# Mixture-of-experts units that add their rows to the output by an accumulating scatter

### What is the reference?

```python
x = moe_in @ w_in;  x = (x * np.cos(x)) @ w_out            # rows y, 2304 x 512
logits = x @ w_gate
noisy = logits + np.log1p(np.exp(x @ w_noise)) * noise
top2 = np.argpartition(-noisy, 2, axis=1)[:, :2]
top2_w = softmax of the two noisy logits                    # from their difference
for e in range(8):
    for k in range(2):
        mask = top2[:, k] == e
        h = np.maximum(x[mask] @ w1[e], 0.0)
        out[mask] += top2_w[mask, k, None] * (h @ w2[e])
```

### Which lines change?

Rows of y are stored whole (512 values, then 16 copies of the difference; the row grows from 528 to 640 values) by one transfer a tile. The order that the four-piece gather needs is put into the columns of w_out and the rows of the gate weights when they are loaded or rounded, and into expert 0's first weights, so the weights of experts 1 to 7 are loaded in whole parts. The units no longer gather sums from `out`: VectorE only scales a block, and the scatter adds to `out` in memory. The difference of a row is no longer part of a piece; five small gathers a unit fetch it (64 bytes a row). The three reordering copies of the first unit move behind the last tile of expert 0 on VectorE, and the transposes that read them move one part later on TensorE.

```diff
-PIECE_W = P + 4
-ROW = QUAD * PIECE_W
+DIFF = 16
+ROW = (QUAD + 1) * P
...
             def store_y(i):
-                for b in range(TB):
-                    rows = ybuf[bass.ds(i * TT + b * P, P), :].rearrange("p (a w) -> p a w", a=QUAD)
-                    sp.dma_start(rows[:, :, 0:P], y_sb[:, b, :].rearrange("p (a w) -> p a w", a=QUAD)
-                                 ).then_inc(y_stored, 16)
+                rows = ybuf[bass.ds(i * TT, TT), :].rearrange("(b p) d -> p b d", p=P)
+                sp.dma_start(rows[:, :, 0:DM], y_sb[:]).then_inc(y_stored, 16)
...
             def load_weights(e):
                 for n in range(QUANTA):
                     sp.wait_ge(w_lo, QUANTA * (e - 1) + n + 1)
-                    if n < 2:
-                        load_spread(e, n, n, raw_in[n])
-                    else:
-                        load_part(e, n)
+                    load_part(e, n)
...
             pe.wait_ge(x_lo, last + 2)
+            second_product(last, range(0, 3))
             first_unit_x((0, 1))
-            second_product(last, range(0, 4))
+            second_product(last, range(3, 6))
             first_unit_x((2,))
-            second_product(last, range(4, FC2))
+            second_product(last, range(6, FC2))
...
+            def unit_exps(u):
+                act.wait_ge(u_din, 16 * UB * u + 16 * UB)
+                nc.scalar.activation(u_w[:, bass.ds(UB * u, UB)], u_diff[:, :, 0], ACT.Exp).then_inc(u_wexp, 1)
...
             def unit_finish(u, j):
                 b = j % UB_A
-                dve.wait_ge(u_wstep, 8 * u + 4 * (j // UB_A) + 4)
+                dve.wait_ge(u_wstep, 4 * u + 4)
                 dve.wait_ge(u_l2, UB * u + j + 1)
-                dve.wait_ge(u_sum[b], 16 * buffer_uses(u, j))
-                nc.vector.scalar_tensor_tensor(out=u_acc[b][0:R], in0=psO2[b][0:R], scalar=u_w[0:R, bass.ds(UB * u + j, 1)],
-                                               in1=u_acc[b][0:R], op0=ALU.mult, op1=ALU.add).then_inc(u_done, 1)
+                if j < UB_A:
+                    dve.wait_ge(u_clear, u + 1)
+                else:
+                    dve.wait_ge(u_sent[b], 16 * buffer_uses(u, j) - 16)
+                nc.vector.tensor_scalar(u_acc[b][0:R], psO2[b][0:R], u_w[0:R, bass.ds(UB * u + j, 1)], None, ALU.mult
+                                        ).then_inc(u_done, 1)
...
-            for j in gathered(0):
-                order_rows(j)
 
             dve.wait_ge(plan_done, PLANNED)
             last = last_tile(dve)
             with dve.Fori(EARLY, last + 1) as g:
                 low_x(g + 1)
                 finish(g - 1)
                 low_h(g)
+            for j in gathered(0):
+                order_rows(j)
             unit_low_x(0, 0)
             finish(last)
...
-            def unit_sums(u, j):
+            def unit_diffs():
+                for j in range(UB):
+                    pool.sem_inc(dma_turn, 1)
+                    nc.gpsimd.indirect_dma_start(u_diff[:, j, :], None, ydiffs, bass.IndirectOffsetOnAxis(idx_d[:, j:j + 1], 0),
+                                                 bounds_check=most_diffs, oob_is_err=False).then_inc(u_din, 16)
 
             def unit_scatter(u, j):
                 pool.wait_ge(u_done, UB * u + j + 3)
                 pool.sem_inc(dma_turn, 1)
                 nc.gpsimd.indirect_dma_start(out, bass.IndirectOffsetOnAxis(idx_out[:, j:j + 1], 0), u_acc[j % UB_A], None,
-                                             bounds_check=most, oob_is_err=False).then_inc(u_sent, 16)
+                                             bounds_check=most, oob_is_err=False, compute_op=ALU.add
+                                             ).then_inc(u_sent[j % UB_A], 16)
 
             def unit(u):
...
                 pool.wait_ge(u_ix, steps + 1)
-                for j in gathered(0):
-                    unit_sums(u, j)
-                pool.wait_ge(u_read, UB * u + UB)
+                pool.wait_ge(u_turned, UB * u + UB - UB_A)
                 unit_indices(0, next_col, steps + 2)
                 for j in gathered(0):
                     unit_pieces(j, idx_ua, j)
                 for j in summed(0):
                     unit_scatter(u, j)
-                pool.wait_ge(u_sent, 16 * UB * u + 16 * (UB_A - 1))
-                for j in summed(0):
-                    unit_sums(u, j + UB_A)
-                pool.wait_ge(u_read, UB * u + UB + UB_A)
+                pool.wait_ge(u_turned, UB * u + UB)
+                pool.wait_ge(u_wexp, u + 1)
                 unit_indices(1, next_col, steps + 3)
                 for j in gathered(1):
                     unit_pieces(j, idx_ub, j - UB_A)
+                unit_diffs()
                 for j in summed(1):
                     unit_scatter(u, j)
-                pool.wait_ge(u_sent, 16 * UB * u + 16 * UB)
+                for b in range(UB_A):
+                    pool.wait_ge(u_sent[b], 16 * buffer_uses(u, b + UB_A if b < UB - UB_A else b))
+                pool.sem_inc(u_clear, 1)
                 pool.sem_inc(dma_turn, 1)
```

More of the change, by code:

```diff
@@ L67 @@
 WE = DC * F2 + FC2 * DM
-STORED = 16 * TB
 PLACE_BITS = WE.bit_length() - 1
@@ L217, in program @@
         assert 4 * FC2 * UA <= g2_at - x2_at and g2_at + 4 * FC2 * UA <= y_at + 4 * DM
-        u_row = at(raw_at + 4 * 2 * QW, "u_row", [P, UB_A, QUAD, PIECE_W])
+        u_whole = at(raw_at + 4 * 2 * QW, "u_whole", [P, UB_A, ROW])
+        u_row = at(raw_at + 4 * 2 * QW, "u_row", [P, UB_A, QUAD, P])
         u_x = [at(raw_at + 4 * (3 * QW + n * DC * UA), f"ux_{m}", [P, DC, UA], F32R) for n, m in enumerate(("hi", "lo"))]
@@ L255, in program @@
         topi = sb("topi", [P, TB, 8], U32)
-        diff = sb("diff", [P, TB, ROW - DM])
+        diff = sb("diff", [P, TB, DIFF])
         expert = sb("expert", [P, 2, TB])
@@ L273, in program @@
         e_div = sb("e_div", [P, 1])
-        u_w = sb("u_w", [P, UB * (UNITS_MAX + 1)])
-        u_div = sb("u_div", [P, UB_A])
+        after_gate = wgn[:].rearrange("p c e -> p (c e)")
+        u_w, after_gate = after_gate[:, 0:UB * (UNITS_MAX + 1)], after_gate[:, UB * (UNITS_MAX + 1):]
+        u_diff, after_gate = after_gate[:, 0:UB * DIFF].rearrange("p (j w) -> p j w", w=DIFF), after_gate[:, UB * DIFF:]
+        u_div, after_gate = after_gate[:, 0:UB], after_gate[:, UB:].bitcast(I32)
+        diff_idx, idx_d = after_gate[:, 0:UCOL], after_gate[:, UCOL:UCOL + UB]
         idx_ua = sb("idx_ua", [P, QUAD, UB_A], I32)
@@ L379, in program @@
         u_in = [sem(f"u_in{i}") for i in range(UB_A)]
-        u_tx = sem("u_tx"); u_ordered = sem("u_ordered"); u_xhi = sem("u_xhi"); u_xlo = sem("u_xlo"); u_read = sem("u_read")
+        u_tx = sem("u_tx"); u_ordered = sem("u_ordered"); u_xhi = sem("u_xhi"); u_xlo = sem("u_xlo"); u_din = sem("u_din"); u_wexp = sem("u_wexp")
         u_l1 = sem("u_l1"); u_hhi = sem("u_hhi"); u_hlo = sem("u_hlo"); u_l2 = sem("u_l2")
-        u_sum = [sem(f"u_sum{i}") for i in range(UB_A)]
-        u_wstep = sem("u_wstep"); u_done = sem("u_done"); u_sent = sem("u_sent"); u_ix = sem("u_ix")
+        u_sent = [sem(f"u_sent{i}") for i in range(UB_A)]
+        u_wstep = sem("u_wstep"); u_done = sem("u_done"); u_clear = sem("u_clear"); u_ix = sem("u_ix")
         u_turned = sem("u_turned"); named = sem("named"); spread = sem("spread"); pieces_known = sem("pieces_known")
@@ L462, in inputs, with by_piece, by_chunk @@
             return [(j, slice(a, b), slice(block_at[j] + a, block_at[j] + b)) for j, a, b in parts]
+        def by_piece(row):
+            return row.rearrange("p (a c i) -> p a c i", a=QUAD, c=DC)
+        def by_chunk(row):
+            return row.rearrange("p (c a i) -> p a c i", a=QUAD, c=DC)
         def y_of_act(i):
@@ L468, in raw_loads @@
         def raw_loads(k, uses):
-            return 16 * min(uses, 1) + (16 * (QUAD if k < 2 else 1) if uses == 2 else 0)
+            return (16 * QUAD if k < 2 else 16) * min(uses, 1) + (16 if uses == 2 else 0)
         def uraw_loads(e, k):
-            return 16 * (QUAD + 1) * (e - 1) + 16 * (QUAD if k < 2 else QUAD + 1)
+            return 32 * (e - 1) + (16 if k < 2 else 32)
         def half_of(k, half):
@@ L482, in _ @@
         def _(sp):
-            sp.sem_inc(y_stored, STORED)
-            sp.sem_inc(d_stored, STORED)
+            sp.sem_inc(y_stored, 16)
+            sp.sem_inc(d_stored, 16)
             def load_v(b, g):
@@ L560, in _ @@
             for n, w in enumerate((w_gate, w_noise)):
-                sp.dma_start(wgn[:, :, n * E:(n + 1) * E], w.rearrange("(c p) e -> p c e", p=P)
-                             ).then_inc(wg_loaded, 16)
+                for c_ in range(DC):
+                    sp.dma_start(wgn[P // QUAD * c_:P // QUAD * (c_ + 1), :, n * E:(n + 1) * E],
+                                 w[P * c_:P * (c_ + 1), :].rearrange("(a i) e -> i a e", a=QUAD)).then_inc(wg_loaded, 16)
             for f in range(TB, FC):
@@ L568, in _ @@
                     sp.wait_ge(zeroed, 4)
```

(109 more changed lines are left out.)

22 lines of the change are left out of this document (4 added, 18 removed).

### What does the profiler show before the change?

The page is one execution under the profiler, slowest core; times in us unless marked ns, Lnnn a source line. Parts: engine busy times, 40 slices in busy tenths (PEclk is TensorE's granted clock), DMA queues, the critical chain, the costliest instruction groups (busy, mean ns, idle before and its releaser), DMA issues. The chain is left out here.

```text
span 1011.6 us, 17890 instructions
## 1 busy us (share of the span) xinstructions
PE 985.6 (97%) x6068; PEld 867.5 (86%) x6068; DVE 599.3 (59%) x1229; ACT 456.4 (45%) x1112; POOL 478.8 (47%) x442
## 2 busy tenths in 40 slices
PE   6989999999999999999999989999999999999997
PEld 5878899889889889889887778989898988989896
DVE  4868866666676586576676653555554553545432
ACT  5869755454454544634537421333333333313321
POOL 2646787222222222222231264766657565766665
PEclk9989999999999999999999998999999999999999
DMA  9876347100100101004207471464645455464222
GB/s 193 184 171 151 93 120 252 33 2 1 31 1 2 29 1 31 0 1 128 71 11 146 128 170 54 151 173 137 144 144 129 115 155 138 148 151 152 67 65 88
DMA packets 118068, 100.15 MB, mean 99 GB/s; under 512 B 82483, under 2 KB 92179, under 8 KB 118000
## 3 DMA queue, kind: packets, MB, share of 16 engines
q1 hardware_dynamic: 101232, 66.38, 26.2%
q0 software_dynamic: 11936, 31.70, 10.9%
q10 hardware_dynamic: 4832, 1.18, 0.6%
HBM read 81.15 MB, written 20.07 MB: 100 GB/s over the span
## 5 line engine op out<-in xcount | busy, mean ns | idle before, releaser
L1887 POOL TENSOR_TENSOR g_lo<-gate,g_hi 128x384 fp32r<-128x384 f32 x95 | 97.8, 1029 | 278.9 <-ACT g_hi L1144 278.9
L1213 ACT ACTIVATE uh_hi<-ps 128x306 fp32r<-128x306 f32 (+1 forms) x112 | 47.6, 425 | 235.0 <-PE ps L159 235.0
L158 PE MATMUL ps<-ux_lo,w_hi 128*128 128x306 f32 (+1 forms) x448 | 136.6, 305 | 0.0
L159 PE MATMUL ps<-ux_hi,w_hi 128*128 128x306 f32 (+1 forms) x448 | 136.0, 304 | 0.0
L157 PE MATMUL ps<-ux_hi,w_lo 128*128 128x306 f32 (+1 forms) x448 | 135.8, 303 | 0.0
L1612 DVE SCALAR_TENSOR_TENSOR uh_lo<-ps,uh_hi 128x306 fp32r<-128x306 f32 (+1 forms) x112 | 53.2, 475 | 137.1 <-ACT uh_hi L1213 137.1
L157 PE MATMUL ps<-x_hi,w_lo 128*128 128x384 f32 x384 | 133.6, 348 | 0.1
L159 PE MATMUL ps<-x_hi,w_hi 128*128 128x384 f32 x384 | 129.4, 337 | 0.0
L158 PE MATMUL ps<-x_lo,w_hi 128*128 128x384 f32 x384 | 129.3, 337 | 0.0
L157 PE MATMUL ps<-w_hi,g_lo 128*128 128x512 f32 x288 | 114.1, 396 | 0.5 <-DVE g_lo L1558 0.5
L159 PE MATMUL ps<-w_hi,g_hi 128*128 128x512 f32 x288 | 114.1, 396 | 0.0
(11 more groups left out here) (238 smaller groups left out, 2096.3 us busy)
## 6 DMA issues: line engine op xcount, KB each, us to landing
xT<-in_w SPq DMA_DIRECT2D x18, 1024.0 KB, 7.4
xT<-in_w SPq DMA_DIRECT2D x56, 256.0 KB, 5.0
out<-table SPq DMA_DIRECT2D x18, 256.0 KB, 3.9
y_rows<-y_sb SPq DMA_DIRECT2D x18, 256.0 KB, 4.8
y_sb<-in_w_out SPq DMA_DIRECT2D x16, 256.0 KB, 3.0
q_raw<-in_q SPq DMA_DIRECT2D x40, 96.0 KB, 3.2
k_raw<-in_k SPq DMA_DIRECT2D x30, 96.0 KB, 2.8
w_raw<-in_w_in SPq DMA_DIRECT2D x4, 512.0 KB, 6.1
```

Of the source, the lines that this page charges most:

```text
L158: nc.tensor.matmul(psum, s_hi, m_lo, start=False, stop=False)
L159: return nc.tensor.matmul(psum, s_hi, m_hi, start=False, stop=stop)
L1213: nc.scalar.activation(u_h[0][:, f, piece_at[piece]], psH[:, f % 2, 0:PIECE[piece]], ACT.Relu).then_inc(u_hhi, 1)
L1887: nc.gpsimd.tensor_tensor(g2[1][:, f % 2, :], gate[:, f % 2, :], g2[0][:, f % 2, :], ALU.subtract).then_inc(glo_done, 1)
```

### What were the times without the change?

| | before |
|---|---|
| time, median of 3 | 1010.31 us |
| profiled execution, its own time | 1013.29 us |
| profiled execution, span | 1011.6 us |
| PE busy | 985.6 us (97%) |
| DVE busy | 599.3 us (59%) |
| ACT busy | 456.4 us (45%) |
| POOL busy | 478.8 us (47%) |
| mean granted TensorE clock | 0.990 |
| moved by the DMA queues | 100.15 MB |

### What happened to the run time?

New time over old: 1.0062, so slower.

The changed kernel is slower: 1015.85 us (median of 5 runs, 1013.17 to 1017.94) against 1009.70 us for the kernel before in the same rounds; the ratio is 1.0062, with a 95% interval of 1.0039 to 1.0084. The profiled execution took 1015.22 us by its own time, with a span of 1013.5 us.

The account below looks back on a forecast made before the run. TensorE was taken to set the time in the units and GpSimd to end the kernel. 1010.3 us, +4.3 for the tail, -1.5 for the entry, gave 1013.1 us, between 1008.5 and 1016.5; slower had 0.57.

Parts of the forecast that it names:

- the tail of GpSimd's list: End of kernel: pieces start earlier (-2.2 us), five difference gathers precede the last scatters (+6.5 us); last scatter +4.3 us.
- the rival by which these gathers of 64 bytes a row take GpSimd half as long: Tail only +1.0 us; with the entry returning -4.7 us, 1006.6 us in all; no own chance given, faster 0.2.
- some tenths: End of kernel: the adding scatter's landing may cost some tenths of a us more, outside the sum.
- The units: TensorE is busy 99.98 of 100 us; VectorE, ScalarE and gathers have slack, so cheaper finish and missing sum gathers gain nothing.
- The entry: Entry to the units: copies moved behind the last expert-0 tile let TensorE resume sooner; 1.5 us counted as gained.
- a new bubble: Entry: TensorE's second product comes directly behind the transposes of h and must wait for ScalarE and VectorE; no separate size.
- Whole loads and stores: Whole weight loads and whole-row stores act where little waits for them; no term in the sum.

Follow-up runs that it names:

- first profile: The kernel before, unchanged, as first profiled: 1013.29 us, span 1011.6 us, 3.6 us above that kernel's median.
- second profile: The kernel before, unchanged, profiled once more because its first profiled execution lay above its median: 1010.2 us, span 1008.5 us.

### Why was the prediction right?

The forecast was slower, by 2.8 us on the median of before (1013.1 us); measured were 1015.85 us, 6.1 us slower. The direction and the place of the loss were right. The sizes were not, and it is partly luck that the time lies within the stated 1008.5 to 1016.5 us, because two of the errors mostly cancelled.

- **Main cause: the tail of GpSimd's list, as forecast, but twice as large.** The forecast took five gathers of differences ahead of the three last scatters at 1.30 us each and 2.2 us less for the missing gathers of sums: +4.3 us until the last scatter starts. This part held; the rival by which these gathers of 64 bytes a row take GpSimd half as long did not, for each took 1.00 us. Measured from the end of VectorE's last transposes to the start of the last scatter it was +5.6 us (16.6 us in the first profile, 22.2 us in the changed kernel). The step that was mis-sized is the adding scatter, put at "some tenths". It holds GpSimd for 1.6 us instead of 1.0, which is 1.2 us for the two scatters ahead of the last, and from the start of the last one to the end of the span it takes 6.8 us instead of 3.6 (second profile). In all the time from the last matmul to the end grew from 6.1 to 15.1 us. With scatters that write instead of adding, this tail was 10.9 us, 4.2 us less, and the kernel took 1009.5 us. With the gathers of differences issued behind the scatters, and nothing else changed, the tail was 12.7 us, because these gathers then end the kernel themselves, and the kernel took 1011.1 us. So each half of the cause is shown by itself; no run took both away.
- **The units: forecast as untouched, because VectorE and ScalarE have slack there. This step failed.** It holds for six of the seven units. In the first one the differences are gathered behind the pieces, ScalarE waits 8.2 us for them, and by the order of its and VectorE's programs the wait reaches TensorE: 3.25 us idle, and in four of the six profiled executions with this order of gathers a granted clock of 0.50 to 0.77 between 640 and 645 us, right behind it. The stretch grew from 386.7 to 391.0 us. With the weights moved behind the next expert's parts the idle time fell to 1.85 us, the stretch to 387.7 us, and the kernel took 1013.4 us. Slack in busy time says nothing of an engine that stands at a wait with other work behind it.
- **The entry: forecast -1.5 us, measured -1.9 us against the first profile and -3.4 us against the second.** From the transposes of the last expert-0 tile's h to the first unit's first product the kernel before took 13.6 and 15.1 us, the changed one 11.7 us, and the five other kernels with the moved copies 9.0 to 11.8 us. The forecast had the mechanism: the copies that VectorE runs ahead of that tile hold up TensorE (2.3 us of idle time in the first profile, 4.0 us in the second, then a granted clock of 0.50 for 5 us), and moving them brings a new bubble (2.1 us). By the trace from which it was worked out the size was nearly right as well. No run put the copies back alone, so that the gain is theirs is argued from these waits.
- **Whole loads and stores: forecast to act "where little waits for them". This was wrong too.** Ahead of the entry the changed kernel is 3.7 us faster than the second profile (6.1 us than the first): TensorE had waited 3.2 us (4.1 in the first) for gathered rows in expert 0, and both waits went. With expert 1's w1 loaded in quarters again, the slowest of these gathers took 8.1 us to land, against 5.2 us with whole loads and 9.5 us before, but TensorE waited only 0.4 us, and the kernel's time, 1016.5 us, did not differ. With the rows stored in pieces as well, 1.6 us of the first wait came back, yet the time from the first gate product to the first unit's product stayed at 67.0 us. So the runs show where the first wait came from, and not what it is worth. What removed the second wait is only argued: it ran beside expert 2's quarter loads, which were not put back.

So the sum was +2.8 us of forecast against +9.0 + 4.3 - 7.1 = +6.2 us by the traces (without the first 540 us, which differ by 1.2 us between these two executions). Behind the entry the forecast was 9 us too low, and the gains ahead of the units, 5.6 us larger than forecast, hid most of that.

### What carries over to other kernels?

Where one engine issues all transfers in order, what the loop prefetches for a next pass can stand ahead of the last results, and in the last pass it is pure delay: put the results first, or let the last pass prefetch nothing (no run here tried the second; the eight gathers of pieces, 10.4 us at 1.30 us each, stand there in both kernels). A scatter that adds in memory saves a gather and an add, but at the end of a kernel its issue and its landing are both on the path, here 0.6 us for each scatter ahead of the last and some 3 us from the start of the last one to the end. And check the first pass of a loop by itself: data that in later passes is there long before may be last in the queue there.

### What did the runs show of the hardware?

- An indirect scatter of 128 rows of 2 KB that adds takes GpSimd 1.56 to 1.62 us to issue in the changed kernel, and its last ones landed 5.2 us after the start of their issue (median); one that writes takes 0.98 to 1.03 us, and the last ones landed after 2.7 us.
- A gather of 128 rows of 64 bytes costs GpSimd the same 1.0 us as one of 128 rows of 512 bytes. Other numbers of rows were not measured.
- A gather's issue took 2.66 us instead of 1.00 while VectorE ran subtracts of 2048 columns with both inputs in SBUF (in the run with the weights behind the parts), and in the changed kernel two issues beside the same subtracts took 2.56 and 1.89 us. The Trainium skill states on the page "SBUF — State Buffer", section "SBUF: two separate sides", that VectorE and GpSimd share one pair of ports that one of them holds for a whole instruction, and that a VectorE operation with two inputs in SBUF is shut out there by, or shuts out, a GpSimd operation that reads SBUF. The Trainium skill adds there that a GpSimd that is locked out cannot write the descriptors of its DMA, which it says of a two-port mode of VectorE. The traces agree in that the issue is longer, 2.66 against 1.00 us; that the ports are the reason was not tested.
- The same stall of 3.25 us on TensorE was followed by a granted clock of 0.66 in one execution and of 1.00 in another.
